# Gate weights gathered by slot with each pass's x and stored by sorted column

### Which function is being tuned?

```python
def _moe_ref(x, w_gate, w_output_gate, w1, w2):
    logits = x @ w_gate
    e_idx = np.argmax(logits, axis=1)
    probs = softmax(logits)
    gate_w = probs[np.arange(N), e_idx]
    eom = 1.0 / (1.0 + np.exp(-(x @ w_output_gate)))
    for e in range(E):                      # E = 8, D = 512, F = 1024
        mask = e_idx == e
        h = np.maximum(x[mask] @ w1[e], 0.0)
        out[mask] = gate_w[mask, None] * eom[mask, e, None] * (h @ w2[e])

def _moe2_ref(x, w_a, w_b, w_out):          # 512 -> 1536 -> 512
    return (x @ w_a) * (x @ w_b) @ w_out
```

### What was edited?

The gates are turned and stored by token ahead of the first pass. Beside each pass's x, GpSimd gathers the gates of its 336 slots into `gates_now`, and SyncE stores them by sorted column beside the token numbers. In the first group of the bilinear layer, gates and token numbers are read back together and turned by one transpose at f = 1 in place of f = 3; the 18 gathers are gone, and GpSimd splits the second group's columns ahead of the wait for the token numbers.

```diff
+    gate_cols_dram = nc.dram_tensor("gate_of_column", (1, NCOL), f32, kind="Internal").ap()
...
-        id_rows = sb("id_rows", [FT, P])
+        col_rows = sb("col_rows", [2 * FT, P])
+        gates_now = sb("gates_now", [P, WB])
...  # SyncE, ahead of the passes
+            by_seq = gate_dram.rearrange("(b s) one -> b (s one)", b=B)
+            sp.wait_ge(gates_turned_out, 1)
+            for c in range(C):
+                r = ROWS[c]
+                sp.dma_start(by_seq[:, c * P:c * P + r], gate_rows[c * B:(c + 1) * B, 0:r]).then_inc(gates_stored, 16)
             sp.wait_ge(starts_ready, 1)
...  # SyncE, in each pass, after the weight loads and the store of the token numbers
+                sp.wait_ge(gate_cols_stored, b * 16 + 16)
+                sp.wait_ge(gates_in, b * (16 * WB) + 16 * WB)
+                sp.sem_inc(alone_sp, 1)
+                sp.dma_start(gate_cols_dram[:, bass.ds(col, W)].rearrange("one (i r) -> r (one i)", r=R), gates_now[0:R, :],
+                             allow_slow_non_contiguous=True).then_inc(gate_cols_stored, 16)
                 sp.wait_ge(y_stored, b * 16 + 16)
...  # SyncE, after the passes, ahead of the last weight loads
+            sp.wait_ge(ids_stored, n_windows * 16 + 16)
+            sp.sem_inc(alone_sp, 1)
+            sp.dma_start(col_rows[0:FT, :], ids_dram[0, 0:N].rearrange("(t p) -> t p", p=P)).then_inc(ids_in, 16)
+            sp.wait_ge(gate_cols_stored, n_windows * 16 + 16)
+            sp.sem_inc(alone_sp, 1)
+            sp.dma_start(col_rows[FT:2 * FT, :], gate_cols_dram[0, 0:N].rearrange("(t p) -> t p", p=P)).then_inc(ids_in, 16)
...
             for m in range(UE, UM):
                 load_last(m)
-            sp.wait_ge(ids_stored, n_windows * 16 + 16)
-            sp.sem_inc(alone_sp, 1)
-            sp.dma_start(id_rows[:], ids_dram[0, 0:N].rearrange("(t p) -> t p", p=P)).then_inc(ids_in, 16)
-            by_seq = gate_dram.rearrange("(b s) one -> b (s one)", b=B)
-            sp.wait_ge(gates_turned_out, 1)
-            for c in range(C):
-                ...
...  # GpSimd
                     slot = pool.value_load(win_slots[0:1, bass.ds(n, 1)], min_val=0, max_val=NS)
+                    pool.wait_ge(gates_in, n * (16 * WB))
+                    pool.sem_inc(alone_pool, 1)
                     nc.gpsimd.tensor_copy(slots_now[:], slots[:, bass.ds(slot, WB)]).then_inc(slot_now, 1)
...
+            def gather_gates(n, now):
+                pool.wait_ge(gate_cols_stored, n * 16 + 16)
+                pool.sem_inc(alone_pool, 1)
+                for i in range(WB):
+                    pool.indirect_dma_start(gates_now[0:R, i:i + 1], None, gate_dram,
+                                            bass.IndirectOffsetOnAxis(ap=now[0:R, i:i + 1].bitcast(u32), axis=0)).then_inc(gates_in, 16)
...
             gather_window(0)
             pool.wait_ge(starts_ready, 1)
             pool.wait_ge(cols_ready, 1)
+            pool.wait_ge(gates_stored, 16 * C)
+            gather_gates(0, slots)
...
                 gather_window(b + 1)
+                gather_gates(b + 1, slots_now)
...  # GpSimd, in a group
+                if not last:
+                    split_columns(g + 1, 1 - par)
                 if first:
                     pool.wait_ge(ids_ready, 1)
-                    pool.wait_ge(gates_stored, 16 * C)
-                    for t in range(FT):
-                        pool.indirect_dma_start(gates[:, t:t + 1], None, gate_dram, ...)
-                if not last:
-                    split_columns(g + 1, 1 - par)
...  # VectorE, ahead of the passes
+            dve.wait_ge(gates_turned, 1)
+            nc.vector.tensor_copy(gate_rows[:], px[0:NT, 0:P]).then_inc(gates_turned_out, 1)
...  # VectorE, in the first group
                     if first and f == 1:
-                        ...
-                    if first and f == 3:
                         dve.wait_ge(ids_turned, 1)
-                        nc.vector.tensor_copy(ids[:], pgate[:, P:P + FT]).then_inc(ids_ready, 1)
+                        nc.vector.tensor_copy(ids[:], pgate[:, 0:FT]).then_inc(ids_ready, 1)
+                        nc.vector.tensor_copy(gates[:], pgate[:, FT:2 * FT]).then_inc(gates_kept, 1)
...  # TensorE, ahead of the passes
+            pe.wait_ge(cols_ready, 1)
+            nc.tensor.transpose(px[0:NT, 0:P], gate_t[:].rearrange("p c b -> p (c b)"), ident[:]).then_inc(gates_turned, 1)
...  # TensorE, in the first group
                     if first and f == 1:
-                        nc.tensor.transpose(pgate[0:NT, 0:P], gate_t[:]...).then_inc(gates_turned, 1)
-                    if first and f == 3:
-                        pe.wait_ge(ids_in, 16)
+                        pe.wait_ge(ids_in, 32)
                         pe.sem_inc(alone_pe, 1)
-                        nc.tensor.transpose(pgate[:, P:P + FT], id_rows[:], ident[0:FT, 0:FT]).then_inc(ids_turned, 1)
+                        nc.tensor.transpose(pgate[:, 0:2 * FT], col_rows[:], ident[0:2 * FT, 0:2 * FT]).then_inc(ids_turned, 1)
```

More of the change, by code:

```diff
@@ L259, in retention_moe_bilinear @@
         gates_in = sem("gates_in")
+        gate_cols_stored = sem("gate_cols_stored")
+        gates_kept = sem("gates_kept")
         gates_squared = sem("gates_squared")
@@ L486, in _ @@
                 load_last(m)
-            sp.wait_ge(ids_stored, n_windows * 16 + 16)
-            sp.sem_inc(alone_sp, 1)
-            sp.dma_start(id_rows[:], ids_dram[0, 0:N].rearrange("(t p) -> t p", p=P)).then_inc(ids_in, 16)
-            by_seq = gate_dram.rearrange("(b s) one -> b (s one)", b=B)
-            sp.wait_ge(gates_turned_out, 1)
-            for c in range(C):
-                r = ROWS[c]
-                sp.dma_start(by_seq[:, c * P:c * P + r], gate_rows[c * B:(c + 1) * B, 0:r]).then_inc(gates_stored, 16)
             sp.wait_ge(y_stored, n_windows * 16 + 16)
@@ L587, in group @@
             def group(g, par, first, last):
+                if not last:
+                    split_columns(g + 1, 1 - par)
                 if first:
                     pool.wait_ge(ids_ready, 1)
-                    pool.wait_ge(gates_stored, 16 * C)
-                    for t in range(FT):
-                        pool.indirect_dma_start(gates[:, t:t + 1], None, gate_dram,
-                                                bass.IndirectOffsetOnAxis(ap=ids[:, t:t + 1].bitcast(u32), axis=0)).then_inc(gates_in, 16)
-                if not last:
-                    split_columns(g + 1, 1 - par)
                 nc.gpsimd.tensor_copy(ids_now[:, par, :], ids[:, bass.ds(g * G, G)]).then_inc(ids_now_ready, 1)
@@ L758, in _ @@
             dve.sem_inc(ids_stored, 16)
+            dve.sem_inc(gate_cols_stored, 16)
             dve.sem_inc(first_in[0], 16)
@@ L993, in group @@
                     if first and f == 1:
-                        dve.wait_ge(gates_turned, 1)
-                        nc.vector.tensor_copy(gate_rows[:], pgate[0:NT, 0:P]).then_inc(gates_turned_out, 1)
-                    if first and f == 3:
                         dve.wait_ge(ids_turned, 1)
-                        nc.vector.tensor_copy(ids[:], pgate[:, P:P + FT]).then_inc(ids_ready, 1)
+                        nc.vector.tensor_copy(ids[:], pgate[:, 0:FT]).then_inc(ids_ready, 1)
+                        nc.vector.tensor_copy(gates[:], pgate[:, FT:2 * FT]).then_inc(gates_kept, 1)
                     if first and 1 <= f <= UM - UE:
@@ L1001, in group @@
                 if first:
-                    dve.wait_ge(gates_in, 16 * FT)
+                    dve.wait_ge(gates_kept, 1)
                     nc.vector.tensor_tensor(gates2[:], gates[:], gates[:], ALU.mult).then_inc(gates_squared, 1)
@@ L1282, in group @@
                     if first and f == 1:
-                        nc.tensor.transpose(pgate[0:NT, 0:P], gate_t[:].rearrange("p c b -> p (c b)"), ident[:]).then_inc(gates_turned, 1)
-                    if first and f == 3:
-                        pe.wait_ge(ids_in, 16)
+                        pe.wait_ge(ids_in, 32)
                         pe.sem_inc(alone_pe, 1)
-                        nc.tensor.transpose(pgate[:, P:P + FT], id_rows[:], ident[0:FT, 0:FT]).then_inc(ids_turned, 1)
+                        nc.tensor.transpose(pgate[:, 0:2 * FT], col_rows[:], ident[0:2 * FT, 0:2 * FT]).then_inc(ids_turned, 1)
                 out_part(NF - 1)
```

### Where does the old version spend its time?

One profiled execution on the slowest core, in us unless ns is written; L12 is line 12 of the kernel. 1 busy time (PEld: TensorE's weight loads), 2 busy tenths in 40 slices (PEclk: granted clock), 3 DMA queues, 4 the chain that ended last, 5 costly groups with the idle time before them and its releaser, 6 DMA issues.

```text
span 874.9 us, 14879 instructions
## 1 busy us (share of the span) xinstructions
PE 851.7 (97%) x5432; PEld 801.1 (92%) x5433; DVE 352.4 (40%) x820; ACT 251.0 (29%) x446; POOL 111.0 (13%) x153
## 2 busy tenths in 40 slices
PE   8999998999999999999979999999999999999995
PEld 6999995999999999999969999999999999999995
DVE  5688887546445554644323221221121121112111
ACT  2343442435444543543213111111111111111111
POOL 1000001110011011050380400130040021001001
PEclk9999998999999999999989999999999999999998
DMA  9777731633753573493601100010020000000000
GB/s 200 185 174 187 174 128 52 228 120 141 252 189 120 200 252 98 160 289 109 203 1 37 49 24 1 24 50 1 0 72 0 0 36 0 0 0 37 1 1 36
DMA packets 93144, 83.75 MB, mean 96 GB/s; under 512 B 61085, under 2 KB 73919, under 8 KB 93103
## 3 DMA queue, kind: packets, MB, share of 16 engines
q1 hardware_dynamic: 88591, 71.45, 27.6%
q0 software_dynamic: 4368, 11.71, 4.5%
q10 hardware_dynamic: 144, 0.04, 0.0%
HBM read 68.16 MB, written 15.04 MB: 95 GB/s over the span
## 4 chain that ended last, share of the span: by engine, by line
PE 93%; issue 2%; DVE 2%; DMA 1%; ACT 1%; DVEq 0%; SPq 0%; POOLq 0%; POOL 0%; ACTq 0%
PE pa L1244 18%; PE po L1264 17%; PE pb L1244 17%; PE py L1196 14%; PE pu L1183 12%; PE pout L1080 4%; PE pscore L1037 2%; PE plog L1100 2%; PE pout L1062 2%; PE pstate L1067 1%; DMA land<-in_moe_w_a_dram 1%; PE px L1165 1%; PE pscore L1107 1%; PE pxT L1048 1%; PE pq L1025 1%
## 5 line engine op out<-in xcount | busy, mean ns | idle before, releaser
L987 DVE TENSOR_TENSOR g_sb<-pb,a_sb 128x384 f32<-128x384 f32 x72 | 40.2, 558 | 298.4 <-PE pb L1244 282.3
L1244 PE MATMUL pb<-x_hi,w_hi 128*128 128x384 f32 x288 | 96.6, 336 | 0.0
L1244 PE MATMUL pb<-x_hi,w_lo 128*128 128x384 f32 x288 | 96.6, 335 | 0.0
L1244 PE MATMUL pb<-x_lo,w_hi 128*128 128x384 f32 x288 | 96.5, 335 | 0.0
L729 ACT COPY a_sb<-pa 128x384 f32<-128x384 f32 x72 | 34.7, 481 | 201.6 <-PE pa L1244 188.1
L1196 PE MATMUL py<-h_hi,w_hi 128*128 128x336 f32 x256 | 83.8, 327 | 0.0
L736 ACT CAST g_hi<-g_sb 128x384 fp32r<-128x384 f32 x72 | 36.9, 513 | 162.2 <-DVE g_sb L987 155.3
L1183 PE MATMUL pu<-x_hi,w_hi 128*128 128x336 f32 x256 | 81.2, 317 | 1.8 <-DVE h_lo L951 1.4
L1244 PE MATMUL pa<-x_hi,w_hi 128*128 128x384 f32 x240 | 81.0, 338 | 0.0
L1183 PE MATMUL pu<-x_lo,w_hi 128*128 128x336 f32 x256 | 81.0, 316 | 0.0
L1183 PE MATMUL pu<-x_hi,w_lo 128*128 128x336 f32 x256 | 81.0, 316 | 0.0
(11 more groups left out here) (197 smaller groups left out, 1616.5 us busy)
## 6 DMA issues: line engine op xcount, KB each, us to landing
land<-in_moe_w_dram SPq DMA_DIRECT2D x64, 512.0 KB, 8.9
y_columns<-y_out SPq DMA_DIRECT2D x8, 672.0 KB, 6.3
q_in<-in_q_dram SPq DMA_DIRECT2D x16, 256.0 KB, 3.3
k_in<-in_k_dram SPq DMA_DIRECT2D x16, 256.0 KB, 4.1
v_in<-in_v_dram SPq DMA_DIRECT2D x16, 256.0 KB, 4.5
x_tokens<-x_tok SPq DMA_DIRECT2D x16, 256.0 KB, 2.2
y_in<-y_columns SPq DMA_DIRECT2D x5, 768.0 KB, 4.2
land<-in_moe_w_b_dram SPq DMA_DIRECT2D x6, 512.0 KB, 9.8
```

Of the source, the lines that this page charges most:

```text
L987: nc.vector.tensor_tensor(g_sb[:], pb[f % 2][:, 0:GT], a_sb[:], ALU.mult).then_inc(prod_done, 1)
L1244: ins = nc.tensor.matmul(acc[:, 0:GT], w[:, cols(d)], x2[:, d, :], start=(d == 0 and n == 0), stop=(d == DC - 1 and n == 2))
```

### How long did it take before?

| | |
|---|---|
| time, median of 3 runs | 877.17 us (876.22 to 878.39) |
| the profiled execution's own time | 876.65 us |
| span in the profile | 874.9 us |
| TensorE busy | 851.7 us, 97% |
| VectorE / ScalarE / GpSimd busy | 40% / 29% / 13% |
| chain that ended last: TensorE | 93% |
| load of a group's columns, issue to landing | 4.2 us (SyncE's five), 10.3 us (GpSimd's one, beside the weight loads) |
| gathers of gates, 18 | 1.26 us from one start to the next |

### What did the forecast say?

The prediction took TensorE to bound the kernel (97% busy): 877.2 - 9.2 (stall removed) + 5 (wait before the bilinear layer) + 1 (first pass) = 874.0 us, range 867 to 882.

### Faster or slower?

Run time went up by 1.8%.

| | before | after |
|---|---|---|
| median time, us | 877.78 (10 runs) | 894.6 (9 runs) |
| ratio to before | | 1.0184, 95% interval 1.0163 to 1.0205 |
| span of the profiled execution, us | 874.9 | 891.0 |

What follows compares the result with a forecast made beforehand.

Steps and rivals of the forecast that it cites:

- The stall that the change takes away: First bilinear group, seventh to ninth feature tile: TensorE loses 9.2 us inside the run of eighteen gate gathers, expected back.
- The wait that the change adds: Before the bilinear layer, GpSimd waits for the last pass's gate store before loading the first group's columns; about 5 us.
- to the issue of the store of gates: Last pass: the store of gates follows the token numbers' store at 388.54.
- three gathers: After the last pass's gate store lands, gathers for the idle pass, 1.26 us apart, bring 397.
- split: GpSimd's split of the first group's columns took 10 us before, so it ends at 412; TensorE started on it at 404.98.
- I let it land at 393: Landing of the last pass's gate store, set at 393 because the DMA engines are idle by 395.
- the load takes about 5 us on idle queues: GpSimd's load of the first group's columns after the idle pass's gathers: about 5 us, bringing 402.
- The first pass loses perhaps 1 us: First pass: its weights and the next x wait for the gate stores; an estimated 1 us.
- The strongest way to the other side: Last store lands at 400, TensorE idles 12 us before the group, clock falls, first pass loses 1 us: 882 us; slower 0.24.

### Why was the prediction wrong?

I forecast 874.0 us, a gain; the kernel took 894.6 us, 1.0184 of the time before. The gain was right, and both of the costs in the sum were far too small: 17.5 us where it has 5, and 8.2 us where it has 1.

**The stall that the change takes away: right.** I said that TensorE lost 9.2 us inside a run of eighteen gathers of single numbers, and after the change the stretch from the second to the ninth feature tile of the bilinear layer's first group is 9.2 us shorter (53.42 to 44.20). With the gathers alone left out of the kernel before and its gates a constant, it took 869.4 us, 0.9892 of its time. One detail was misread: TensorE and ScalarE stood with nothing to release them, but VectorE waited for ScalarE.

**The wait that the change adds: named rightly, far too small.** I wrote that GpSimd cannot load the first group's columns before the last pass's gates are stored, since the gates of the idle pass (gathered ahead for a pass that never comes) are gathered into the same buffer first, and put it at 5 us. It cost 17.5 us, and this is the main cause of the measured time: with the gather for the idle pass left out, and all else of the change kept, the kernel took 877.65 us, 17 us less. Counted from the first weight load of the last pass (374.85 before, 383.63 after), the steps were:

| step | predicted, us | measured, us |
|---|---|---|
| to the issue of the store of gates | 14 | 13.1 |
| issue to release of GpSimd | 4 | 11.8 |
| three gathers | 4 | 4.0 |
| load of the columns | 5 | 10.0 |
| split | 10 | 6.6 |
| sum | 37 | 45.5 |

Two steps failed. "I let it land at 393" took the moment at which the DMA engines fall idle for the landing of the store. In the profile after they are idle from 402 to 408, and GpSimd is released only at 408.5. A run with this store put ahead of the weight loads in its queue still needed 10.3 us from issue to release. And "the load takes about 5 us on idle queues" forgot what the delay moves the load into: at 412.55 it met the store of the last pass's results (412.76) and the first six of the ten weight loads of the bilinear layer (from 416.85), and took 10 us, as it had beside weight loads before. That this company makes it slow is likely but not shown: no run has GpSimd's load on idle queues.

Together the steps make 8.5 of the 12.5 us that were missing. The rest was not in the sum at all. TensorE finished the last pass 2 us sooner than before (30.86 us in place of 32.98, from store to store), which only lengthened its wait. And it began the group at half clock: TensorE had been idle for 12.3 us before its first product at 424.35, and from 424.3 to 430 the granted clock was 0.50, the lower of its two levels (1.2 GHz of 2.4). The fifteen products after the split took 4.2 us (429.13 to 433.33), where twelve take 2.08 us at full clock; I estimate 1.6 us from that.

The Trainium skill, "DMA: Bandwidth & Descriptors", section "Anatomy of one DMA — SWDGE (gpsimd) path", says of a transfer issued from GpSimd that the semaphore follows only when the last byte is confirmed in the target memory, which can take surprisingly long for HBM, and puts the whole fixed cost at about 2 us. This store goes by SyncE's queue; its pause would look like such a wait, but no run here shows that it is one, and over 6 us passed, so the measurement decides.

**"The first pass loses perhaps 1 us": wrong, it lost 8.2 us.** I named the weights and the next x, but let them wait for the stores of the gates alone. Those stores held GpSimd to 160.8 us. Its gather of the second pass's x then also stood behind the three gathers of the first pass's gates and their landing, and began at 170.5 us in place of 158.2; TensorE waited 6.6 us for that x. With the gather for the idle pass left out and this x gathered ahead of the first pass's gates, the kernel took 867.52 us, 0.9885 (0.985 to 0.992) of the time before, although its weight loads still stood behind the stores of the gates; its first pass took 32.34 us in place of 39.91.

**The strongest way to the other side** that I named, 882 us, was the right one: the last store landing at 400, TensorE idle 12 us and its clock down. Counted from the last pass's first weight load, its landing is 25 us (374.85 to 400) and the measured release 24.9 us (383.63 to 408.53). It still fell 12.6 us short, since it kept the 1 us for the first pass and the 5 us for the load.

So the gain of 9.2 us was real and was paid back nearly three times over: 17.5 us before the bilinear layer and 8.2 us in the first pass. Both were costs of order on GpSimd; without them the change is worth 1.15% (867.52 us).

### What carries over to other kernels?

When work moves off a busy stretch into a loop that seems to have room, follow the engine's program order through the first and the last turn: there the loop's slack is missing, and a turn that only keeps the count (a gather for a pass that does not exist) can hold back what comes after. A step that waits for a store of scattered numbers should be charged from issue to release as a row of the same kind shows it, not to the moment at which the DMA engines fall idle. A transfer that is delayed should be priced by what it will then run beside.

### What did the runs show of the hardware?

A store of 336 single numbers from 112 partitions to DRAM released its waiter 11.8 us after the issue in the profile after, over 6 us of it with the DMA engines idle (402 to 408). The other seven stores of that profile took 11.4 to 15.3 us. Put ahead of the weight loads it needed 10.3 us, and from 396 to 400, while it was still open, the loads behind it moved 45 GB/s at a DMA share of 0.81; from 402 to 404, after the release, 336 GB/s. What the store waits for in that time was not tried.

A run of 18 gathers of 128 numbers kept the DMA engines only 2% busy and yet stopped TensorE and ScalarE together, and VectorE behind ScalarE. The chain of waits of the kernel before, then ScalarE's and VectorE's timelines:

```profile
445.06 0.70 PE po L1264 x3
445.76 0.54 issue
...
454.73 3.56 PE pa L1244 x10
```

```profile
454.81 0.48 ACT L729 COPY a_sb<-pa 128x384 f32<-128x384 f32 x1 [11.40 <-remote]
```

```profile
455.38 0.56 DVE L987 TENSOR_TENSOR g_sb<-pb,a_sb 128x384 f32<-128x384 f32 x1 [10.71 <-ACT a_sb L729]
```

TensorE's pace broke at 445.8, and its products followed one another again from 454.7, at a granted clock of 0.50 until 458.3. ScalarE's copy at 454.81 is of a product that ended at 442.97. In the kernel before, the trace shows no packet on the instruction queues from 435 to 452 us, and the next one at 455.9, when TensorE was already running again. The Trainium skill, "Runtime: NRT & Kernel Launch", section "Instruction fetch mechanics", says that engines fetch their instructions in blocks of 16 KiB by DMA. The trace agrees on the size for one instruction queue (25 packets, 0.41 MB), but shows no late block whose landing ends the stall. That the gathers cause the stall is shown by leaving them out; by what link they stop the other engines stays open. Three gathers at a time, as in the changed kernel, left no such stall.
